# Gated linear attention with two feed-forward layers: value products in two parts, a new order of updates in the first two periods, loads moved

### What does this kernel compute?

```python
def _attn_ref(q, k, v, f_logit):            # B, H, S, D = 4, 8, 768, 48
    f = 1.0 / (1.0 + np.exp(-f_logit))
    state = np.zeros((B, H, D, D), dtype=np.float32)
    for t in range(S):
        state = f[:, :, t, :, None] * state + np.einsum('bhd,bhe->bhde', k[:, :, t], v[:, :, t])
        y[:, :, t] = np.einsum('bhd,bhde->bhe', q[:, :, t], state)
    return y

def _moe_ref(x, w_in, w_out):               # x (3072, 384), w_in (384, 2048), w_out (2048, 384)
    h = x @ w_in
    g = np.where(h > 0.0, h, np.exp(np.minimum(h, 0.0)) - 1.0)
    return g @ w_out

def _moe2_ref(x, w_in, w_out):
    h = np.maximum(x @ w_in, 0.0)
    return h * h @ w_out

def reference(...):
    attn_out = _attn_ref(...)
    x = attn_out.transpose(0, 2, 1, 3).reshape(B * S, H * D)
    return _moe2_ref(_moe_ref(x, ...), ...)
```

### What was edited?

`PT` gets a third range of blocks for each pair, which holds the scores of level 6 (`scores6`) in place of `cross` and a part of `g`. `values(c, h, z)` is now for one half z of the keys. For z = 0 one matmul meets both query halves (128 columns, the own block and the level 6 block of `PT`, read as one operand with a stride); for z = 1 there are 64 columns. The two calls stand on either side of a feed, and `last_column` follows the second. `v` has a single buffer, and the second pair of the first tile uses `g` for it. In the first two periods the updates of queries and keys stand in front of the activation and the weight split of their step, ScalarE's `take5`, `take6`, `gates` and `y_copy` move, and loads are issued in another order, at the start too. In the first tile both `new_state` calls stand before the second pair's values.

```diff
@@ -76,8 +76,8 @@
         ghi, glo = sb("ghi", [P, 2, TOK], F32R), sb("glo", [P, 2, TOK], F32R)
         ffn = (wts, raw, xs, xo, xhi, xlo, e, g, ghi, glo)
 
-        PT = sb("PT", [P, 2, 2, X, HP])
-        rows = PT[:, :, :, :, :].rearrange("p i j x t -> p (i j x t)")[:, 0:B * DM].rearrange("p (b n) -> p b n", b=B)
+        PT = sb("PT", [P, 2, 3 * X, HP])
+        rows = PT[:, :, :, :].rearrange("p i x t -> p (i x t)")[:, 0:B * DM].rearrange("p (b n) -> p b n", b=B)
         ps = whole.enter_context(nc.psum_tensor("ps", [P, 8, 512], F32))
         sems = {n: whole.enter_context(nc.semaphore(n)) for n in (
             "hidden_done", "e_ready", "relu_ready", "m_ready", "g_ready", "ghi_ready", "glo_ready",
...
@@ -185,8 +184,13 @@
             return pair(c, h, "Y" if l in (1, 3) else "A")
         return pair(c, h, "A" if l % 2 else "Y")
 
-    def cross(c, h):
-        return g[:, :, 0:X // 2 * 64] if second(c, h) else cross_all[:, :, :]
+    def scores(h):
+
+        return PT[:, h % 2, 0:2 * X, :].rearrange("p (j x) t -> p j x t", j=2)
+
+    def scores6(h):
+
+        return PT[:, h % 2, 2 * X:3 * X, :].rearrange("p (j a) t -> p j (a t)", j=2)
 
     def krow(c, h):
         return e[:, :, :] if second(c, h) else krow_all[:, :, :]
...
@@ -287,8 +294,8 @@
         def load_v(c, h):
 
             if past(c, h, 2):
-                sp.wait_ge(s_u, count(c, h, 1, -1))
-            sp.dma_start(v[:, h % 2, :, :], vn[bass.ds(c * B + 2 * h, UB), :, :]
+                sp.wait_ge(s_u, count(c, h, 1, 0))
+            sp.dma_start(v(c, h), vn[bass.ds(c * B + 2 * h, UB), :, :]
                          .rearrange("u s n -> s u n")).then_inc(s_v[h % 2], 16)
 
         def load_padded_v(c, h):
...
@@ -305,6 +312,11 @@
                 sp.dma_start(to[:, :, 0:D], at[:, :, 0:D]).then_inc(s_vz[h % 2], 16)
                 sp.dma_start(to[:, :, 4 * P - D:4 * P], at[:, :, DM - D:DM]).then_inc(s_vz[h % 2], 16)
 
+        def load_half(c, h, u):
+
+            sp.dma_start(keys_of(c, h)[:, u * W:(u + 1) * W], qk[c * B + 2 * h + u, :, W:2 * W]).then_inc(s_k_in[h % 2], 16)
+            sp.dma_start(gate[:, h % 2, u * W:(u + 1) * W], fl[c * B + 2 * h + u, :, :]).then_inc(s_f[h % 2], 16)
+
         def load_weights(chunks):
             for i in chunks:
                 if i >= 4:
@@ -321,60 +333,54 @@
                 load_gates(c, h + 2)
             if more(c, h):
                 load_padded_v(c, h + 1)
-                load_v(c, h + 1)
-            for i in range(4):
-                load_weights_beside(c, f + i)
             if more(c, h, 2):
                 load_k(c, h + 2)
-            load_weights_beside(c, f + 4)
+            if more(c, h):
+                load_v(c, h + 1)
             if more(c, h, 2):
                 load_q(c, h + 2)
-            for i in range(5, 8):
-                load_weights_beside(c, f + i)
 
         def first_period():
+            load_weights_beside(1, 0)
             load_padded_v(1, 1)
-            load_v(1, 1)
-            for f in range(3):
+            for f in range(1, 3):
                 load_weights_beside(1, f)
             load_gates(1, 2)
-            for f in range(3, 8):
+            for f in range(3, 7):
                 load_weights_beside(1, f)
+            load_gates(1, 3)
+            load_weights_beside(1, 7)
 
         def second_period():
             load_k(1, 2)
+            load_v(1, 1)
             load_weights_beside(1, 8)
             load_q(1, 2)
-            load_gates(1, 3)
             load_weights_beside(1, 9)
             load_padded_v(1, 2)
-            load_v(1, 2)
             for f in range(10, 16):
                 load_weights_beside(1, f)
             load_k(1, 3)
+            load_v(1, 2)
             load_q(1, 3)
 
         load_q(0, 0)
-        sp.dma_start(gate[:, 0, W:2 * W], fl[1, :, :]).then_inc(s_f[0], 16)
+        load_half(0, 0, 1)
         load_q(0, 1)
-        sp.dma_start(mask_words, mask_d).then_inc(s_mask_in, 16)
         sp.dma_start(ident[:], ident_d).then_inc(s_ident, 16)
-        sp.wait_ge(*level(s_mm, 0, 1, 0))
-        load_gates(1, 0)
-        load_weights(range(2))
-        sp.wait_ge(*level(s_mm, 0, 1, 1))
-        load_gates(1, 1)
-        load_weights(range(2, FIRST_SPLIT))
-        sp.wait_ge(*level(s_mm, 0, 1, 2))
         sp.wait_ge(s_zero, 4)
         load_padded_v(0, 0)
         load_v(0, 0)
-        sp.wait_ge(*level(s_mm, 0, 1, 3))
+        load_weights(range(2))
+        load_gates(1, 0)
+        load_weights(range(2, FIRST_SPLIT))
+        load_gates(1, 1)
+        load_q(1, 0)
+        sp.wait_ge(*level(s_mm, 0, 1, 2))
+        load_k(1, 0)
         load_padded_v(0, 1)
         load_v(0, 1)
-        sp.wait_ge(*level(s_mm, 0, 1, 4))
-        load_q(1, 0)
-        load_k(1, 0)
+        sp.wait_ge(s_last, 2)
         load_weights(range(FIRST_SPLIT, FIRST_SPLIT + 4))
         load_padded_v(1, 0)
         load_v(1, 0)
...
+                nc.scalar.activation(scores(h)[rows, :, :, 32:64], data[rows], ACT.Copy).then_inc(s_ev5, 1)
 
         def take6(c, h):
 
             act.wait_ge(*level(s_mm, c, h, 6))
             if past(c, h, 2):
-                act.wait_ge(s_y, count(c, h, 1, 0))
-            nc.scalar.activation(cross(c, h), level_pair(c, h, 6)[:, :, 0:X // 2 * 64], ACT.Copy).then_inc(s_ev6, 1)
+                act.wait_ge(s_y, count(c, h, 1, -1))
+            nc.scalar.activation(scores6(h), level_pair(c, h, 6)[:, :, 0:X // 2 * 64], ACT.Copy).then_inc(s_ev6, 1)
 
         def krow_copy(c, h):
 
@@ -525,46 +531,54 @@
...
 
         def first_period():
-            for f in range(5):
+            for f in range(4):
                 ffn_step(f)
-            hidden_copies(1, 5)
+            hidden_copies(1, 4)
             gates(1, 2, True)
             nc.scalar.activation(warm[:, 1:2], warm[:, 0:1], ACT.Exp)
+            high(1, 4)
+            split_weights(split_at(1, 4))
+            hidden_copies(1, 5)
+            take5(1, 0)
             high(1, 5)
             split_weights(split_at(1, 5))
-            take5(1, 0)
-            ffn_step(6)
+            hidden_copies(1, 6)
             take6(1, 0)
-            ffn_step(7)
+            high(1, 6)
+            split_weights(split_at(1, 6))
+            hidden_copies(1, 7)
             krow_copy(1, 0)
+            high(1, 7)
...
-                      qk[0:UB, :, W:2 * W].rearrange("u p n -> p u n")).then_inc(s_k_in[0], 16)
+            high(1, 14)
+
+        act.dma_start(keys_of(0, 0)[:, 0:W], qk[0, :, W:2 * W]).then_inc(s_k_in[0], 16)
         act.dma_start(gate[:, 0, 0:W], fl[0, :, :]).then_inc(s_f[0], 16)
         act.dma_start(keys_of(0, 1).rearrange("p (u n) -> p u n", u=UB),
                       qk[UB:2 * UB, :, W:2 * W].rearrange("u p n -> p u n")).then_inc(s_k_in[1], 16)
         act.dma_start(gate[:, 1, :].rearrange("p (u n) -> p u n", u=UB),
                       fl[UB:2 * UB, :, :].rearrange("u p n -> p u n")).then_inc(s_f[1], 16)
+        act.dma_start(mask_words, mask_d).then_inc(s_mask_in, 16)
         act.wait_ge(s_warm, 1)
         nc.scalar.activation(warm[:, 0:1], e[:, 0, 0:1], ACT.Sigmoid)
         gates(0, 0, True)
@@ -603,7 +617,7 @@
     def _(pool):
         nc.gpsimd.memset(q[:, :, :, 0:1], 0.0)
         nc.gpsimd.memset(queries(0, 0)[:, :, 0:1], 0.0).then_inc(s_zero, 1)
-        nc.gpsimd.memset(PT[:], 0.0).then_inc(s_zero, 1)
+        nc.gpsimd.memset(PT[:, :, 0:2 * X, :], 0.0).then_inc(s_zero, 1)
         nc.gpsimd.memset(state[:, :, :], 0.0).then_inc(s_zero, 1)
         nc.gpsimd.memset(vz[:, :, :, :, D:P - D], 0.0).then_inc(s_zero, 1)
 
...
@@ -683,32 +697,32 @@
 
         def first_period():
             ffn_step(0)
+            k_update(1, 0, 1)
             ffn_step(1)
-            k_update(1, 0, 1)
+            k_update(1, 0, 2)
             ffn_step(2)
-            k_update(1, 0, 2)
+            k_update(1, 0, 3)
             ffn_step(3)
-            k_update(1, 0, 3)
+            k_update(1, 0, 4)
+            k_update(1, 1, 0)
+            keep_last(1, 1)
             ffn_step(4)
-            k_update(1, 0, 4)
-            keep_last(1, 1)
...
@@ -848,12 +862,16 @@
             dve.wait_ge(s_r, nth(c, f + 1))
             nc.vector.tensor_tensor(out=gs, in0=gs, in1=es, op=ALU.add).then_inc(s_g, 1)
 
-        def step(c, h, l):
-
-            q_update(c, h, l)
+        def rest(c, h, l):
+
             if l < MASKED:
                 take(c, h, l)
             double(c, h, l)
+
+        def step(c, h, l):
+
+            q_update(c, h, l)
+            rest(c, h, l)
 
         def period(c, h):
             f = 8 * h
@@ -895,23 +913,40 @@
 
         def first_period():
             ffn_step(0)
-            ffn_step(1)
-            step(1, 0, 1)
-            ffn_step(2)
-            step(1, 0, 2)
-            ffn_step(3)
-            step(1, 0, 3)
-            ffn_step(4)
-            step(1, 0, 4)
-            step(1, 1, 0)
-            ffn_step(5)
-            step(1, 0, 5)
-            step(1, 1, 1)
-            ffn_step(6)
```

(171 more changed lines are left out.)

5 lines of the change are left out of this document (1 added, 4 removed).

### What did one profiled run look like?

How to read it: one execution, slowest core, us unless ns; L and a number is a source line. 1 busy time by engine, 2 the same in 40 slices (tenths; PEclk the granted TensorE clock), 3 DMA queues, 4 the chain that set the end, 5 groups by cost and what they waited for, 6 DMA issues and landing times.

```text
span 1038.7 us, 29136 instructions
## 1 busy us (share of the span) xinstructions
PE 979.2 (94%) x12740; PEld 835.6 (80%) x12740; DVE 525.2 (51%) x758; ACT 391.3 (38%) x685; POOL 306.4 (30%) x243
## 2 busy tenths in 40 slices
PE   5779789999899999999999999999999999999998
PEld 4667667778787877878787888998999999999998
DVE  5556655768486766768343655333233332333322
ACT  3434344534352443435343445223242332422323
POOL 5535745636263534445342464000000000000000
PEclk6678888999999999999999999999999999999999
DMA  6542243130212021212000432001000010000000
GB/s 203 145 124 68 71 116 87 55 94 22 74 54 73 23 73 60 66 53 84 3 2 2 130 98 77 31 1 62 1 31 30 0 61 0 30 30 0 31 1 30
DMA packets 54177, 56.98 MB, mean 55 GB/s; under 512 B 19504, under 2 KB 46384, under 8 KB 54064
## 3 DMA queue, kind: packets, MB, share of 16 engines
q1 hardware_dynamic: 51376, 44.02, 14.6%
q10 hardware_dynamic: 2688, 11.27, 3.0%
HBM read 45.84 MB, written 9.44 MB: 53 GB/s over the span
## 4 chain that ended last, share of the span: by engine, by line
PE 90%; issue 4%; DVE 3%; ACT 1%; DMA 1%; POOL 0%; SPq 0%; DVEq 0%; ACTq 0%; POOLq 0%
PE ps L1473 7%; PE ps L1472 7%; PE ps L1477 7%; PE ps L1017 7%; PE ps L1511 7%; PE ps L1510 6%; PE ps L1514 6%; PE ps L1128 6%; PE ps L1151 5%; PE ps L1130 5%; PE ps L1153 5%; PE ps L1137 5%; PE ps L1157 5%; PE ps L1079 3%; PE ps L1034 1%
## 5 line engine op out<-in xcount | busy, mean ns | idle before, releaser
L1426 DVE TENSOR_TENSOR g<-g 128x512 f32<-128x512 f32 x96 | 66.8, 696 | 263.9 <-ACT g L1346 263.9
L643 POOL TENSOR_TENSOR glo<-g,ghi 128x512 fp32r<-128x512 f32 x80 | 108.8, 1359 | 261.8 <-ACT ghi L476 252.7
L1346 ACT ACTIVATE g<-ps 128x512 f32<-128x512 f32 x112 | 66.9, 597 | 284.7 <-PE ps L1477 280.4
L1472 PE MATMUL ps<-xhi,wts 128*128 128x512 f32 x336 | 131.9, 393 | 0.7 <-ACT xhi L461 0.7
L1473 PE MATMUL ps<-xhi,wts 128*128 128x512 f32 x336 | 131.9, 393 | 0.0
L1511 PE MATMUL ps<-wts,ghi 128*128 128x384 f32 x380 | 128.9, 339 | 0.0
L1510 PE MATMUL ps<-wts,ghi 128*128 128x384 f32 x380 | 127.6, 336 | 0.0
L469 ACT ACTIVATE e<-ps 128x512 f32<-128x512 f32 x80 | 47.8, 598 | 208.6 <-PE ps L1137 208.5
L846 DVE TENSOR_SCALAR e<-e 128x512 f32<-128x512 f32 x80 | 39.7, 496 | 123.3 <-ACT e L469 123.2
L1017 PEld LDWEIGHTS ps<-q,k 48*63 48x63 f32 (+6 forms) x4576 | 71.7, 137 | 37.6 <-issue 26.4
L1128 PE MATMUL ps<-xhi,wts 128*128 128x512 f32 x240 | 100.4, 418 | 1.3 <-ACT g L470 1.3
(11 more groups left out here) (123 smaller groups left out, 1687.6 us busy)
## 6 DMA issues: line engine op xcount, KB each, us to landing
raw<-w SPq DMA_DIRECT2D x64, 192.0 KB, 2.4
q<-qk SPq DMA_DIRECT2D x22, 256.0 KB, 4.0
gate<-fl SPq DMA_DIRECT2D x10, 512.0 KB, 4.9
k<-qk SPq DMA_DIRECT2D x10, 512.0 KB, 3.7
v<-vn SPq DMA_DIRECT2D x12, 384.0 KB, 3.5
x<-xo ACTq DMA_DIRECT2D x6, 768.0 KB, 3.4
xs<-x ACTq DMA_DIRECT2D x6, 768.0 KB, 4.3
out<-PT SPq DMA_DIRECT2D x24, 192.0 KB, 1.9
```

Source lines behind the costliest of these rows:

```text
L643: nc.gpsimd.tensor_tensor(out=glo[:, f % 2, :], in0=g[:, f % 2, :], in1=ghi[:, f % 2, :].bitcast(F32), op=ALU.subtract).then_inc(s_glo, 1)
L1472: nc.tensor.matmul(h, w(0, k), xhi[:, k, :], start=(k == 0), stop=False)
```

### How long did it take before?

| | |
|---|---|
| time, median of 3 | 1040.33 us (1036.58 to 1042.66) |
| profiled execution: its time, its span | 1040.49 us, 1038.7 us |
| PE (TensorE matmul) busy | 979.2 us, 94% |
| PE weight load busy | 835.6 us, 80% |
| DVE (VectorE) busy | 525.2 us, 51% |
| ACT (ScalarE) busy | 391.3 us, 38% |
| POOL (GpSimd) busy | 306.4 us, 30% |
| the chain that ended last | PE 90%, issue 4%, DVE 3%, ACT 1%, DMA 1% |

### What was predicted before the run?

TensorE was taken to bound the kernel, busy for 979 of 1039 us. The terms summed as 1040.3 - 15.5 (gaps) - 2.8 (first tile) + 2 (last column) - 3 (updates) = 1021 us, range 1012 to 1033 us.

### Did it help?

The kernel now needs 3.0% less time.

The kernel after takes 1010.13 us (median of 4, 1009.35 to 1011.53), the kernel before on the same chip 1041.49 us (1036.58 to 1045.88). The ratio is 0.9702, with a 95% interval of 0.9656 to 0.9748: 31 us or 3.0% faster. The forecast was 1021 us with a range of 1012 to 1033 us. The direction was right; the gain was half as large again as forecast and lies outside the range. Medians here are of all executions; the ratios compare fast executions alone, which leaves out one slow one, of 1055.5 us, of the kernel with the value products put back.

What follows compares the result with a forecast made beforehand.

Steps and rivals of the forecast that it cites:

- Gaps as instructions that come too slowly: Issue gaps amid the value products, after some 190 small matmuls; 80% of 19.3 us in ten later pairs saved, 15.5 us.
- Value products' own time: TensorE's 2.7 us busy per pair of units: same columns in fewer matmuls, so almost nothing expected back.
- The first tile: Three issue gaps there, 5.6 us; with 128 instead of 192 matmuls in a row, half saved, 2.8 us.
- The last column's wait: Last column directly waits for the last value product; one matmul's 172 ns, twelve times, costs 2 us.
- The updates put first: First two periods: query updates ahead of activation and weight split save perhaps 3 us over six levels.
- Moved loads at zero: Loads issued at other moments: put at zero, though they may cost or bring 3 us.
- The side of loss: Shortage reappears before next small products; last column's wait and delayed activations cost 5 to 8 us: 1047 us; slower 0.05.

Runs made afterwards that it cites:

- the mixed order: Kernel after with only the second period's order of ScalarE and GpSimd put back, the first period's new order kept: 1006.35 us, ratio 0.9663.

### Why was the prediction right in its mechanism and too small?

**The main cause.** With the value products alone put back to their old form, and every other part of the change kept, the kernel took 1045.8 us (ratio 1.0024 to before, 0.9988 to 1.0059). So the merged and split value products carry the whole gain of 31 us. They ended a shortage of instructions. TensorE's instructions come in packets of 16384 bytes (256 instructions, by the 768 matmuls and 768 weight loads that went away with 6 packets), no two of them less than 3.25 us apart. 192 small matmuls of 225 ns each took 2.1 us where no gap was in them and 2.4 us of busy time where one was, so 128 use such a block up in 1.4 to 1.6 us, by estimate. The reading that fits the runs is that two block ends close together, mostly both in one dense run, leave TensorE dry, for up to 3.3 us: with 32 calls more at the very start, which move every block end by half a block, the gaps moved to other pairs. In the kernel before the waits in front of the value products alone came to 24.9 us.

**The step that failed: the sizes of three terms.** The forecast had the path right and put too little on it: "almost nothing" for the value products' own time, where the runs showed 4.2 us; 2.8 us for the first tile, where they showed 6.1 us; and no cost for a gap but its own length, where the steady pairs (the eight pairs of tiles 2 to 5) had another 1.7 us of half clock. There the forecast comes to 11 us, 12.4 for gaps less 1.4 for the last column, and 19.1 us were measured: 14.4 us less idle time, some 2.8 us of own time, and 1.7 us of clock (the last two are estimates from the numbers below).

**Gaps as instructions that come too slowly: right.** The forecast read the issue gaps, in which TensorE waits for nothing that the profile shows, as instructions arriving too slowly in a long dense run, and expected them to end with shorter runs. 128 small matmuls more in each steady pair, put between two feeds, gave 1024.5 us; the same 128 in one row with the others gave 1039.9 us. The kernel before with nothing changed but one feed moved in front of the value products took 1029.9 us. In the steady pairs idle time fell from 16.5 to 2.1 us, 14.4 us. The forecast took 80% of 19.3 us for ten pairs, so 12.4 us for these eight. In the two pairs of tile 1 it took 3.1 us, and there the issue waits at the value products and the last column fell from 4.5 to 3.6 us only.

**Value products' own time: wrong, a term that was mis-sized.** The forecast counted columns, found them equal, and expected "almost nothing" of the busy time. Pairs without an issue gap took 45.7 us with the products split alone and 45.4 us with them merged too: 0.35 us for each pair, some 4.2 us for twelve. The products of a pair were busy for 2.4 us before and 2.0 us after. A matmul of 64 columns lasted 225 ns, one of 128 columns 272 ns: between these two sizes the time did not follow the columns alone. Merging also takes instructions away, and it was the larger half of the change: split alone 1027.1 us, merged alone 1016.1 us, both 1010.1 us.

**The first tile: half of what it brought.** Its end got 6.1 us shorter, the forecast had 2.8 us. There is no feed there, and the packets of q8 started 3.4 to 4.8 us apart in this stretch (kernels before and after, products unmerged, products put back). My estimate is that the whole stretch runs at their rate: with the products unmerged and the new order kept it took 14.0 us instead of 10.3 us, 3.7 us for 128 matmuls or one block. One block time, at least 3.25 us, was the size to take, not half of the gaps seen. The other 2.4 us may be the new order or chance: the old products in the old order took 16.4 us in one trace and 14.8 us in another.

**What a gap costs beyond itself: left out.** In the kernel before, one steady pair took 50.6 us where its neighbours took 47.8; the granted clock was at half (0.50) for 3.4 us in it, behind gaps of 0.8 and 2.3 us in which TensorE stood still. The steady pairs of the kernel after have no such stretch. That is 2.8 us, 1 us of it idle time. That the gaps bring the stretches, the 128 added matmuls bear out: with them in a row five of the eight steady pairs had a stretch of 3.4 us, with them spread none. In all traces only steady pairs with a gap of 1.8 us or more had one, though not each of them: pairs with a gap of 2.0 or 2.2 us had none.

**The last column's wait: about right in size, not in kind.** 2 us were forecast against the gain, from a matmul's length. TensorE's matmuls stand still for 0.06 us there, 0.7 us for twelve pairs; but a split pair without gaps takes 0.25 us more than an unsplit one, 3 us for twelve, mostly because the products' two parts take longer than one row of them.

**The updates put first: wrong.** The forecast gave them 3 us. With the old orders of all engines in the first two periods the kernel took 1012.0 us, ranges overlapping: the first of the two periods gets 5.5 us faster by the new order, and the second gives 5.4 us back, as the next gates with a table load of 1.28 us on either side now stand ahead of a query update (over all kernels timed, this second one took 44.5 to 47.5 us with the new order and 41.3 to 43.0 us with the old). With the second period's order put back alone, the kernel took 1006.4 us (1004.4 to 1007.4).

**Moved loads at zero: right as far as the noise lets one see.** At their old moments 1010.3 us, ratio 0.9759 (0.9718 to 0.98) against 0.9702 (0.9656 to 0.9748).

**The side of loss: it did not come.** The shortage was feared to reappear in front of the next small products. It can: with merged but unsplit products over 1 us of idle time stood in four of the eight pairs. The new form keeps its dense runs to 160 and 112 matmuls, and one issue gap of 0.56 us was left in the steady pairs.

What stays open: how much of the half-clock stretches in the two pairs of tile 1 (25 + 7 us before, 13 + 16 us after) was a cause and how much a consequence, and so what made these two pairs 5.0 us shorter together; and whether the gain of the mixed order is 4 us or less, since it was not timed beside the kernel after.

### What carries over to other kernels?

Count instructions as well as columns where TensorE runs many small matmuls in a row. Here the issue gaps in the middle of such runs ended 0.97 to 1.62 us after a packet of 16384 bytes of the instruction queue had landed; fewer, wider matmuls (1016.1 us against 1045.8) or a feed in between (1029.9 against 1041.5 us) took a good part of them away, and 64 matmuls more at the start only moved them to other places. In the unbroken dense stretch of the first tile 128 matmuls more took 3.7 us, and packets were never less than 3.25 us apart, so price merged matmuls by blocks there. Check a new order of work by stage, not by total: here what was won in one period, 5.5 us, was lost in the next.

### What did the runs show of the hardware?

- Instruction packets of 16384 bytes never started less than 3.25 us apart, in fourteen kernels, and between 180 and 540 us every issue gap of over 0.5 us ended 0.97 to 1.62 us after one had landed. One feed of nine large matmuls lasted 2.2 us and has 18 instructions with its weight loads; between 600 and 1000 us, in the second layer, packets started 19.6 us or more apart in the kernels before and after, and no issue gap was over 0.5 us.
- A 64-row by 32-column matmul took 225 ns with 64 columns and 272 ns with 128, and a pair's products 2.0 us in 128 matmuls instead of 2.4 us in 192, for the same columns.
- The granted clock of the first 40 us cannot be trusted in every trace: the kernel before shows 0.73 and 0.50 in its two first stretches of 20 us, the kernel after 1.00 in both, while their key transposes at 39 us last 417 and 421 ns (273 ns at the full clock later, and 421 ns again from 153.7 us on in the kernel after, where its record has 0.50), and both reach them at the same moment.
